# The last scatter of a routed expert kernel on its own semaphore, awaited by SyncE

**Profiler page.** One profiled execution on the slowest core, in us unless ns is written; L12 is line 12 of the kernel. 1 busy time (PEld: TensorE's weight loads), 2 busy tenths in 40 slices (PEclk: granted clock), 3 DMA queues, 4 the chain that ended last, 5 costly groups with the idle time before them and its releaser, 6 DMA issues.

```text
span 371.6 us, 7371 instructions
## 1 busy us (share of the span) xinstructions
PE 356.7 (96%) x2413; PEld 307.7 (83%) x2413; DVE 282.3 (76%) x536; ACT 207.3 (56%) x455; POOL 190.1 (51%) x212
## 2 busy tenths in 40 slices
PE   6989999999999999999999999999999999999992
PEld 3977999899999898999999854577888888888882
DVE  3699876887878799536175676898889888889882
ACT  2875564564555492115211352777788778777880
POOL 3578535281714303123121346777777777777752
PEclk9999999999999999999999999999999999999998
DMA  8988559392944047001498385697522222121110
GB/s 119 235 167 208 108 160 181 86 203 69 208 94 145 2 137 260 0 23 42 141 373 337 120 275 152 196 315 288 154 76 74 80 68 65 57 68 33 43 38 17
DMA packets 71495, 50.32 MB, mean 135 GB/s; under 512 B 52682, under 2 KB 63211, under 8 KB 71452
## 3 DMA queue, kind: packets, MB, share of 16 engines
q1 hardware_dynamic: 67574, 39.44, 40.1%
q0 software_dynamic: 1808, 5.31, 4.7%
q10 hardware_dynamic: 2070, 5.03, 4.0%
HBM read 45.40 MB, written 4.87 MB: 135 GB/s over the span
## 4 chain that ended last, share of the span: by engine, by line
PE 81%; DVE 7%; ACT 3%; DMA 3%; issue 2%; SPq 1%; POOL 1%; DVEq 0%; POOLq 0%; ACTq 0%
PE psum L1729 13%; PE psum L1929 13%; PE psum L1894 10%; PE psum L1609 5%; PE psum L1809 5%; PE psum L1598 5%; PE psum L1906 4%; PE psum L1562 4%; PE psum L1914 4%; PE psum L1552 3%; PE psum L1574 2%; PE psum L1581 2%; PE psum L1639 2%; DMA early<-m_rows 1%; PE psum L1875 1%
## 5 line engine op out<-in xcount | busy, mean ns | idle before, releaser
L720 POOL TENSOR_TENSOR late<-w1m,late 128x512 fp32r<-128x512 f32 x47 | 61.3, 1319 | 20.8 <-ACT late L990 20.7
L1443 DVE TENSOR_TENSOR late<-arena,late 128x640 fp32r<-128x640 f32 x60 | 59.0, 1002 | 8.6 <-ACT late L1001 6.8
L1729 PE MATMUL psum<-halves 128*128 128x384 f32 x288 | 54.5, 340 | 0.0
L990 ACT ACTIVATE late<-w1m 128x512 fp32r x62 | 38.9, 632 | 24.4 <-PE psum L1894 16.1
L1929 PE MATMUL psum<-late,xt_high_low 128*128 128x320 f32 x280 | 50.9, 313 | 0.0
L1894 PE MATMUL psum<-late 128*128 128x512 f32 x180 | 49.1, 405 | 1.0 <-POOL late L720 0.8
L1729 PEld LDWEIGHTS psum<-halves 128*128 128x128 f32 x288 | 49.3, 188 | 0.1
L1001 ACT ACTIVATE late<-arena 128x640 fp32r x60 | 44.0, 738 | 6.3 <-PE psum L1929 3.1
L1929 PEld LDWEIGHTS psum<-late,xt_high_low 128*128 128x128 f32 x280 | 42.8, 188 | 0.0
L1894 PEld LDWEIGHTS psum<-late 128*128 128x128 f32 x180 | 31.7, 188 | 8.6 <-POOL late L720 2.5
L583 POOL TENSOR_SCALAR early<-early 128x320 f32<-128x320 f32 x12 | 12.1, 1011 | 34.9 <-ACT early L807 34.9
(11 more groups left out here) (278 smaller groups left out, 730.4 us busy)
## 6 DMA issues: line engine op xcount, KB each, us to landing
arena<-in_moe_w_dram SPq DMA_DIRECT2D x8, 1280.0 KB, 8.4
w1m<-in_moe_w_dram SPq DMA_DIRECT2D x8, 1024.0 KB, 9.0
early<-m_rows SPq DMA_DIRECT2D x10, 512.0 KB, 4.8
w_rest<-in_moe_w_dram SPq DMA_DIRECT2D x38, 128.0 KB, 2.6
arena<-in_moe_w_spatial_dram ACTq DMA_DIRECT2D x6, 384.0 KB, 3.8
x_rows<-early SPq DMA_DIRECT2D x12, 192.0 KB, 2.1
heads<-in_q_dram SPq DMA_DIRECT2D x12, 160.0 KB, 4.7
heads<-in_k_dram SPq DMA_DIRECT2D x12, 160.0 KB, 4.5
```

Source lines behind the costliest of these rows:

```text
L720: g.tensor_tensor(w1l[k % 2], w1m[:, ds(e * 2 * FF + k % 2 * FF + k // 2 * 512, 512)], w1h[k % 2].bitcast(fp32), ALU.subtract).then_inc(m_ ...
L990: A.activation(w1h[k % 2], w1m[:, ds(e * 2 * FF + k % 2 * FF + k // 2 * 512, 512)], ACT.Copy).then_inc(m_1h, 1)
L1443: V.tensor_tensor(w2l[:, i * QW:(i + 1) * QW], w2s[:, ds(e * NFT * DM + i * QW, QW)], w2h[:, i * QW:(i + 1) * QW].bitcast(fp32), ALU.subtr ...
L1729: last = T.matmul(PS[n % 4][:, 0:HALF], v_[s_][:, dt * P:(dt + 1) * P], w_[half][:, s_ * HALF:(s_ + 1) * HALF], start=s_ == 0 and i == 0, ...
```

**Old kernel.**

| what | value |
|---|---|
| time, median of 3 runs | 372.16 us (370.95 to 375.73) |
| the profiled execution: its own time | 373.6 us |
| its span | 371.6 us |
| PE busy | 356.7 us (96%) |
| DVE busy | 282.3 us (76%) |
| ACT busy | 207.3 us (56%) |
| POOL busy | 190.1 us (51%) |
| mean granted TensorE clock | 0.993 |

**Task.**

```python
for b in range(B):                      # B=2, S=768, D=320, E=8, F=1024
    prev_e = -1
    for s in range(S):
        fresh_e = int(np.argmax(logits[b, s]))
        if s == 0 or local_gate[b, s] < 0.5:
            e = fresh_e
        else:
            e = prev_e if prev_e >= 0 else fresh_e
        prev_e = e
        ...
        h = np.maximum(x[b, s] @ w1[e], 0.0)
        out[b, s] = p[e] * (h @ w2[e])
```

**Patch.** The last scatter increments a new semaphore, `d_end`, in place of `d_out`. GpSimd's final wait covers the scatters before it only, and SyncE's program ends with a wait for `d_end`.

```diff
-        d_xs, d_out = sem2("d_xs"), sem("d_out")
+        d_xs, d_out, d_end = sem2("d_xs"), sem("d_out"), sem("d_end")
...
             for i in range(NB3):
                 sp.wait_ge(d_w1t[i], 32 * len(range(i, NT3, NB3)))
+            sp.wait_ge(d_end, 16)
...
-            def scatter(j):
+            def scatter(j, landed=d_out):
                 if j == 0:
                     pool.wait_ge(r_one, OUT_AT)
                 pool.wait_ge(m_ys, j + 1)

                 g.indirect_dma_start(out=out_rows, out_offset=bass.IndirectOffsetOnAxis(
                     ap=sidx[:, j:j + 1].bitcast(u32), axis=0), in_=ys, in_offset=None,
-                    bounds_check=bound, oob_is_err=False).then_inc(d_out, 16)
+                    bounds_check=bound, oob_is_err=False).then_inc(landed, 16)
...
                 scatter(j - 1)
-                scatter(j)
-                pool.wait_ge(d_out, 16 * (j + 1))
+                scatter(j, d_end)
+                pool.wait_ge(d_out, 16 * j)
```

**Effect.** Change in run time: -0.48%.

| | before | after |
|---|---|---|
| median over 22 runs each | 373.05 us (370.84 to 376.34) | 370.8 us (369.7 to 374.32) |
| span of the profiled execution | 371.6 us | 369.5 us |
| TensorE busy | 356.7 us | 356.9 us |
| start of the last store to the end of the span | 5.6 us | 4.0 us |

The ratio of after to before is 0.9952 (95% interval 0.9932 to 0.9971), that is a gain of 0.0048 * 373.05 = 1.8 us; the two medians alone are 2.25 us apart. The ratio is well inside 2%, and its interval does not reach 1.

What follows compares the result with a forecast made beforehand. The prediction took the kernel to be bound by TensorE up to its last tile, with the change acting only behind the last store. It summed 372.16 - 0.6 = 371.6 us, between 369.8 and 373.6 us.

Steps and rivals of the forecast that it cites:

- Nothing before the last store changes: Up to the last tile: TensorE, busy 96% of the span, and all instructions before stay as they are.
- the other 3.0: After the store's 1.66 us under way: about 3.0 us for its signal, the waiting engine's wake and the program's way out.
- 0.3 to 1.0 us of it goes: At the program's end: GpSimd leaves its nested branches while the store is in flight, saving 0.3 to 1.0 of 3.0 us.
- The common closing of all engines keeps the rest: At the program's end: what is not saved of the 3.0 us stays, as the common closing of all engines.
- SyncE's wait costs no other work: At SyncE's program end: it stands idle in one wait of 38.6 us, with no branches behind the new wait.
- The way to a slower time: Behind the landing: SyncE leaves its wait later and its closing steps, some 1 us, outweigh GpSimd's saving, for 373.0 us.
- The total: Whole kernel: 372.16 - 0.6 = 371.6 us, between 369.8 and 373.6; within 2% 0.98.

**Why the prediction was right.**

The main cause of the measured outcome: GpSimd closes its program with an instruction called DRAIN, its drain, which takes 2.7 us. Before, this drain started only when the last store had landed and GpSimd had left its wait and its branches (at 368.7 us in the trace). After, it runs while the store is in flight and ends 2.8 us behind GpSimd's work on the store (366.46 to 369.2). From the start of the last store to the end of the span that is 5.6 us before and 4.0 us after. With the wait given back to GpSimd alone, the separate semaphore kept, the kernel ran at 1.0025 of the time before (1.0005 to 1.0045), with 6.0 us behind the start of the store: the whole gain was gone.

Point by point:

- *Nothing before the last store changes.* Right. TensorE was busy 356.7 and 356.9 us.
- *Behind GpSimd's issue of the last store lie 4.66 us with no instruction; 1.66 us are the store under way, and the change can act only on the other 3.0.* The bound held, but the reading under it was wrong twice. The last DMA traffic, at 368.2 to 368.6 us, was taken for the store and is one packet of instructions; the store's data was through before 368.1. And the 3.0 us are not empty: GpSimd's drain fills 2.7 of them, and only the views of busy time, which leave it out, show nothing there. With the separate semaphore awaited by GpSimd the trace gives 2.4 us from the store's issue to its landing; counted from 365.97 in the kernel before, that is 368.4 us, some 0.3 us before GpSimd's drain starts.
- *0.3 to 1.0 us of it goes, because GpSimd walks out of its branches during the flight.* Too small, and for a reason that is the lesser part. The branches did move: before, GpSimd passed the last two at 368.4 and 368.5 us, behind the landing; after, it passed the last at 365.4. They are the 0.3 us between landing and drain. The term left out the drain, which moved with them. Before, 1.8 us lay between the end of GpSimd's work on the store (366.94) and the start of its drain (368.7); after, the drain runs in that time, and its end sets the end of the kernel. Behind the start of the store remain 0.97 us of work, 2.8 us to the end of the drain and 0.2 us of closing semaphores, 4.0 us where 5.6 us stood.
- *The common closing of all engines keeps the rest.* Wrong. In the trace before, GpSimd's drain alone fills 368.7 to 371.4 us, and all that is common to the engines comes in the 0.2 us behind it.
- *SyncE's wait costs no other work.* Right. Up to the landing it was idle either way. With the wait moved to ScalarE the time behind the start of the store was again 4.0 us, so SyncE has no merit of its own beyond being idle.
- *The way to a slower time: SyncE's closing steps now lie behind the landing.* They do, but they are short. SyncE saw the landing at 367.9 us, its drain of 13 ns came at 368.1, and it then waited 1.3 us for the others. With 2.5 us of needless work added on GpSimd behind the last store the end moved by 2.4 us, so it is GpSimd that is last there, and not SyncE.
- *The total.* 371.6 us from 372.16, a gain of 0.6 us, was forecast; 370.8 us and a gain of 1.8 us (0.48%) by the ratio was measured. The sum was too small by a factor of three, and the gain lies outside the 0.3 to 1.0 us. That the time fell in the range is no merit of the mechanism: the range of 369.8 to 373.6 us would have held a gain of nothing too. Nearness to 371.6 us is partly luck, since the kernel before measured 373.05 us over 22 runs and not 372.16; a gain of 0.6 us from there is 372.4 us.

The Trainium skill, "VectorE: DVE Perf Modes", section "The DRAIN you can't avoid", says that the drains which the runtime puts ahead of and behind a kernel take about 12 ns on all five engines. The drains judged here carry a line of the kernel's own program, so that sentence does not speak of them. SyncE's 13 ns are near its figure. GpSimd's 2686 ns are not, and whoever carries the figure over to it misses the whole effect.

What stays open is why the drain needs 2.7 us. Each of the six traces has one more drain of GpSimd, at the program's start, before GpSimd had issued any DMA. In the kernel before, it is recorded for 173 ns and ends less than 0.1 us behind GpSimd's last memset (0.41 to 0.51 us):

```profile
L1996 POOLq DRAIN  x1: 173/173/173, 0.4 to 0.4; - x1
```

So a drain of GpSimd is not always long. Whether the DMAs issued in between make the difference was not tried. Open is also why two kernels in which GpSimd waits for the last store at its end, after a change to its program, show 0.4 us between its last two semaphore instructions where the others show 0.1 us. And the device time is 2.0 us longer than the span in the kernels before and after the change, but 1.7 to 1.8 us longer in the three variants of the experiments that were run several times, for no cause that any run shows; a ratio and a trace of a variant can differ by that much.

**What to carry to other kernels.**

At the end of a program each engine still has its closing to do, and its length differs between engines. Look up in the trace what closes last and how long it takes. These instructions are not counted as busy, so a view of busy time shows an empty stretch there. An engine with a long closing should finish its own work and waits first, and the wait for the last transfer belongs on an engine that is already idle and whose own closing is short. The gain is bounded by the smaller of the two delays that now overlap. Here these were the 1.8 us from the end of GpSimd's work on the store to the start of its drain, and the 2.7 us of the drain; 1.6 us were gained. In microseconds it should be the same in a kernel of another length, which was not measured. After such a change work that is put on GpSimd behind its last store is not free: 2.5 us of it cost 2.4 us here.

**What the runs showed of the hardware.**

- GpSimd's closing drain ended 2.7 to 2.8 us after the later of GpSimd's last work and its last wait: behind a store (366.46 to 369.2), behind two subtractions (367.25 to 370.0), and behind a finished wait and two branches (368.7 to 371.4). Why it takes so long is open. A second drain with only a wait and branches between the two took 41 ns. At the program's start, behind four memsets and before GpSimd's first DMA, GpSimd's drain ended less than 0.1 us after the last of them.
- A drain's recorded length can hold the engine's unfinished work: 5814 ns on GpSimd where two subtractions of together 2.50 us and over half of a store were still running, and 594 ns on ScalarE, where one operation of 590 ns was. Its end, against the end of that work, is the number to read. ScalarE's drain behind an idle wait took 13 ns.
- A stretch with DMA traffic near the end of the span was one packet of instructions, 0.02 MB; the queue has to be looked up before such traffic is called a store.
